# Second dense layer as three products of rounded halves, low halves of the weights in scratch memory

**Profiler page.** One profiled execution on the slowest core, in us unless ns is written; L12 is line 12 of the kernel. 1 busy time (PEld: TensorE's weight loads), 2 busy tenths in 40 slices (PEclk: granted clock), 3 DMA queues, 4 the chain that ended last, 5 costly groups with the idle time before them and its releaser, 6 DMA issues.

```text
span 1255.2 us, 23932 instructions
## 1 busy us (share of the span) xinstructions
PE 1172.6 (93%) x8096; PEld 1036.5 (83%) x8096; DVE 902.8 (72%) x1998; ACT 743.0 (59%) x1651; POOL 680.0 (54%) x714
## 2 busy tenths in 40 slices
PE   4666799999999999999999999999999999998998
PEld 2455699899799899889989979999777888887886
DVE  7999999999999998998999998600661554334400
ACT  5778788777688777778777667622114343433342
POOL 4766666545556545465655544521116776667833
PEclk9968899999999999999999999999989999999999
DMA  5232122411241321131141123051245234454100
GB/s 138 64 93 57 30 72 60 107 34 23 72 106 30 91 66 35 42 101 48 50 106 33 28 63 84 6 181 72 78 153 185 85 116 176 178 180 163 39 10 12
DMA packets 156405, 102.50 MB, mean 82 GB/s; under 512 B 86717, under 2 KB 135869, under 8 KB 156288
## 3 DMA queue, kind: packets, MB, share of 16 engines
q1 hardware_dynamic: 148784, 84.77, 23.4%
q0 software_dynamic: 4000, 11.28, 2.5%
q10 hardware_dynamic: 3504, 4.93, 1.1%
HBM read 91.50 MB, written 11.27 MB: 82 GB/s over the span
## 4 chain that ended last, share of the span: by engine, by line
PE 84%; ACT 3%; POOL 3%; issue 3%; DVE 2%; POOLq 1%; ACTq 0%; DVEq 0%; SPq 0%
PE mB L1337 24%; PE mB L1350 14%; PE oB L1414 7%; PE sB L1569 7%; PE mB L1569 6%; PE sB L1391 6%; PE tB L1450 6%; PE mB L1574 3%; PE sB L1574 3%; PE tB L1609 2%; PE oB L1435 1%; PE tB L1291 1%; PE mB L1360 1%; DVE e_lo L924 1%; PE oB L1561 1%
## 5 line engine op out<-in xcount | busy, mean ns | idle before, releaser
L878 DVE MAX8 top<-work 128x8 f32<-128x576 f32 x432 | 304.1, 746 | 0.0
L690 POOL TENSOR_TENSOR score<-score,under 128x576 f32<-128x576 f32 x144 | 185.5, 1288 | 104.8 <-ACT under L1162 104.2
L1337 PE MATMUL mB<-x_hi,w_hi 128*128 128x256 f32 (+1 forms) x768 | 235.7, 307 | 3.6 <-POOL x_lo L731 2.1
L1337 PE MATMUL mB<-x_hi,w_lo 128*128 128x256 f32 (+1 forms) x768 | 228.4, 297 | 0.0
L1337 PE MATMUL mB<-x_lo,w_hi 128*128 128x256 f32 (+1 forms) x768 | 228.3, 297 | 0.0
L890 DVE MATCH_REPLACE8 work<-top,work 128x576 f32<-128x576 f32 x288 | 211.8, 743 | 0.0
L1350 PE MATMUL mB<-hT,wo 128*128 128x256 f32 (+1 forms) x768 | 195.1, 406 | 0.0
L1350 PEld LDWEIGHTS mB<-hT,wo 128*128 128x128 f32 x768 | 142.0, 190 | 35.1
L923 DVE CAST e_hi<-e_raw 128x4096 fp32r<-128x4096 f32 x16 | 48.4, 3026 | 162.2 <-SPq L663 114.7
L725 POOL TENSOR_TENSOR hT<-hT,b_sb 128x256 f32<-128x256 f32 (+1 forms) x96 | 78.9, 823 | 133.0 <-ACT b_sb L1101 132.1
L1337 PEld LDWEIGHTS mB<-x_hi,w_hi 128*128 128x128 f32 x768 | 146.7, 191 | 4.2 <-issue 2.5
(11 more groups left out here) (183 smaller groups left out, 2407.8 us busy)
## 6 DMA issues: line engine op xcount, KB each, us to landing
e_raw<-in_moe_w_dram SPq DMA_DIRECT2D x16, 2048.0 KB, 11.7
wo<-in_moe_w_out_dram SPq DMA_DIRECT2D x32, 768.0 KB, 4.9
vsb<-in_v_dram SPq DMA_DIRECT2D x64, 128.0 KB, 2.5
qraw<-in_q_dram SPq DMA_DIRECT2D x63, 64.0 KB, 2.1
kraw<-in_k_dram SPq DMA_DIRECT2D x31, 128.0 KB, 2.5
rows_dram<-yrow ACTq DMA_DIRECT2D x15, 256.0 KB, 2.1
hT<-in_moe_w_a_dram SPq DMA_DIRECT2D x12, 256.0 KB, 3.6
hT<-in_moe_w_b_dram SPq DMA_DIRECT2D x12, 256.0 KB, 2.9
```

What stands on the lines that cost most here:

```text
L690: pool.tensor_tensor(tile_scores(m), tile_scores(m), under[:, :], ALU.subtract).then_inc(masked, 1)
L878: ins = dve.max(best8, src)
L1337: ins = pe.matmul(bank[:, 0:size], ww[:, w, kk, at], x[:, kk, 0:size], start=n == 0, stop=n == 3 * KD - 1)
```

**Old kernel.**

- time, median of 3 runs (lowest to highest): 1260.19 us (1258.74 to 1262.23)
- time of the profiled execution, its span: 1257.1 us, 1255.2 us
- busy in the span: PE, weight loads, DVE, ACT, POOL: 93%, 83%, 72%, 59%, 54%
- chain of waits, PE's share of the span: 84%
- of it the a and b units (line 1337), the y units (line 1350): 24%, 14%
- mean granted TensorE clock: 0.976 of full speed
- ScalarE's copy of one y result out of PSUM (line 1105): 403 ns
- DMA: moved, mean rate: 102.50 MB, 82 GB/s
- load of one block of w_out (768 KB), issue to landing: 4.9 us, 32 times

**Task.**

```python
# attention: batch 4, heads 8, sequence 576, head dim 64, float32
scores = scale * np.matmul(q, k.transpose(0, 1, 3, 2))
kth = np.partition(scores, -32, axis=-1)[..., -32:-31]
attn = softmax(np.where(scores >= kth, scores, -1e9))
x = attention output as (2304, 512)
# dense layer: w_a, w_b 512 x 1536, w_out 1536 x 512
a = x @ w_a
b = x @ w_b
x = a * b @ w_out
# experts: top-1 of 8, w1 512 x 1024, w2 1024 x 512
ye = np.maximum(xe @ w1[e], 0.0) @ w2[e]
out[mask] = gate_w[mask, None] * ye
```

**Modification.** The y product becomes three products of rounded halves: high w_out by high h, high w_out by low h, low w_out by high h. So the hidden tile is stored as two halves: GpSimd multiplies a by b into a ring of three tiles, ScalarE rounds it (round_h), GpSimd subtracts (lower_h), one block later. w_out too is split at the start: 12 pieces join the 24 of w_a and w_b in the same 24 slots. The high halves of w_a and w_b stay in SBUF; their low halves go to scratch memory and come back a block at a time, 256 KB for each a or b unit, through a ring of six tiles. Both halves of w_out are stored to scratch memory too and come back for each output block. The plan of the slots gives the y units a new cost; some tiles of SBUF change place. The core of the diff (the reordering of tiles in SBUF and the new semaphores' names are left out):

```diff
-        items += [(("y", c, d, f, f + 1), 0.00169 * sizes[c]) for d in range(n_d) for f in range(n_ff)]
+        items += [(("y", c, d, f, f + 1), 0.036 + 0.00127 * sizes[c]) for d in range(n_d) for f in range(n_ff)]
...
-    PIECE = FF // 3
-    PIECES = 2 * KD * 3
+    PIECE = DM
+    STEPS = FF // PIECE
+    BLOCKS = PIECE // P
+    W_PIECES = 2 * KD * STEPS
+    PIECES = W_PIECES + KF
     FIRST_SPLIT = 1
+    PIECE_SLOT = []
+    for w in range(W_PIECES):
+        PIECE_SLOT.append(FIRST_SPLIT + w)
+        if w % 2 and len(PIECE_SLOT) - w - 1 < KF:
+            PIECE_SLOT.append(FIRST_SPLIT + w)
+    CHUNKS = 2 * B
+    HALVES = 2 * KF
...
+        low_dram = nc.dram_tensor("low_dram", (HALVES, P, DM), F32).ap()
+        out_hi_dram = nc.dram_tensor("out_hi_dram", (KD, P, FF), F32).ap()
+        out_lo_dram = nc.dram_tensor("out_lo_dram", (KD, P, FF), F32).ap()
...
-        w_lo = sb1("w_lo", [P, 2, KD, FF], F32R)
-        wo = sb1("wo", [P, 2, KF, P])
+        h_hi = sb1("h_hi", [P, KF, WIDEST], F32R)
+        LOWS = 6
+        w_lo = sb1("w_lo", [P, LOWS, DM], F32R)
...
-        b_sb = sb1("b_sb", [P, B_RING, WIDEST])
-        hT = sb1("hT", [P, KF, WIDEST])
-        stage_w = hT[:, :, :].rearrange("p k c -> p (k c)")
-        STAGES = 6
-        yT = sb1("yT", [P, KD, WIDEST])
-        yrow = sb1("yrow", [TP, DM])
...
+        h_lo = sb1("h_lo", [P, KF, WIDEST], F32R)
+        wo_hi = sb1("wo_hi", [P, 2, FF], F32R)
+        wo_lo = sb1("wo_lo", [P, 2, FF], F32R)
+        B_RING = 3
+        STAGES = 6
+        late = sb1("late", [P, KD * WIDEST + DM + 2 * B_RING * WIDEST])
+        stage_w = late[:, 0:STAGES * PIECE]
+        a_from, b_from = KD * WIDEST + DM, KD * WIDEST + DM + B_RING * WIDEST
+        yT = late[:, 0:KD * WIDEST].rearrange("p (k c) -> p k c", k=KD)
+        yrow = late[:, KD * WIDEST:a_from]
+        a_sb = late[:, a_from:b_from].rearrange("p (i c) -> p i c", i=B_RING)
+        b_sb = late[:, b_from:b_from + B_RING * WIDEST].rearrange("p (i c) -> p i c", i=B_RING)
+        stage_lo = h_lo[:, :, :].rearrange("p k c -> p (k c)")
+        stage_hi = wo_hi[:, :, :].rearrange("p j n -> p (j n)")
...
+        def unit_no(unit, of):
+
+            return (2 * of_batch(unit, of) + unit[1]) * HALVES + 2 * unit[2] + "ab".index(unit[0])
+
+        def piece_of(n):
+
+            order = []
+            for w in range(W_PIECES):
+                order.append(("w", w // KD % 2, w % KD, w // (2 * KD)))
+                if w % 2 and len(order) - w - 1 < KF:
+                    order.append(("out", len(order) - w - 1))
+            return order[n]
...
+        def stored(n):
+
+            return sum(16 if piece_of(i)[0] == "w" else 32 for i in range(n % STAGES, n + 1, STAGES))
+
+        def all_stored(eng, count):
+
+            for n in range(count - STAGES, count):
+                eng.wait_ge(split_out[n % STAGES], stored(n))
+
+        def pieces_at(g, s):
+
+            return [n for n in range(PIECES) if g == 0 and PIECE_SLOT[n] == s]
+
+        def y_end(chunk, d):
+
+            batch, c = chunk // 2, chunk % 2
+            plan = PLAN_FIRST if chunk == 0 else PLAN
+            s = next(s for s in range(SLOTS) if any(u[:3] == ("y", c, d) and u[4] == KF for u in plan[s]))
+            return (batch + 1) * SLOTS + s
+
+        OUT_LOADS = {}
+        for i in range(CHUNKS * KD):
+            at = y_end((i - 2) // KD, (i - 2) % KD) + 1 if i >= 2 else A_FIRST + 1 + i
+            OUT_LOADS.setdefault((at // SLOTS, at % SLOTS), []).append(i)
...
-            def load_piece(w):
-
-                if w >= STAGES:
-                    sp.wait_ge(w_low, w - STAGES + 1)
-                src, kk, c = (w_a, w_b)[w // (3 * KD)], w // 3 % KD, w % 3
-                sp.dma_start(stage_w[:, w % STAGES * PIECE:(w % STAGES + 1) * PIECE],
-                             src[kk * P:(kk + 1) * P, c * PIECE:(c + 1) * PIECE]).then_inc(piece_in[w % STAGES], 16)
-
-            def load_wo(batch, c, d):
-                i = (2 * batch + c) * KD + d - 2
-                if i >= 0:
-                    made(sp, ("y", i // KD % 2, i % KD), i // KD // 2 + 1)
-                sp.dma_start(wo[:, d % 2, :, :], w_out[:, d * P:(d + 1) * P].rearrange("(k p) n -> p k n", p=P)
-                             ).then_inc(wo_in[d % 2], 16)
+            def load_piece(n):
+
+                if n >= STAGES:
+                    sp.wait_ge(w_low, n - STAGES + 1)
+                what = piece_of(n)
+                if what[0] == "w":
+                    _, w, kk, c = what
+                    src = (w_a, w_b)[w][kk * P:(kk + 1) * P, c * PIECE:(c + 1) * PIECE]
+                else:
+                    src = w_out[what[1] * P:(what[1] + 1) * P, :]
+                sp.dma_start(stage_w[:, n % STAGES * PIECE:(n % STAGES + 1) * PIECE], src
+                             ).then_inc(piece_in[n % STAGES], 16)
+
+            def store_piece(n):
+
+                what, at = piece_of(n), slice(n % STAGES * PIECE, (n % STAGES + 1) * PIECE)
+                sp.wait_ge(w_low, n + 1)
+                low = stage_lo[:, at].bitcast(F32).rearrange("p (j n) -> p j n", n=P)
+                if what[0] == "w":
+                    _, w, kk, c = what
+                    units = slice(2 * c * BLOCKS + w, 2 * (c + 1) * BLOCKS, 2)
+                    sp.dma_start(low_dram[units, :, kk * P:(kk + 1) * P].rearrange("j p n -> p j n"), low
+                                 ).then_inc(split_out[n % STAGES], 16)
+                else:
+                    cols = slice(what[1] * P, (what[1] + 1) * P)
+                    high = stage_hi[:, at].bitcast(F32).rearrange("p (j n) -> p j n", n=P)
+                    sp.dma_start(out_lo_dram[:, :, cols].rearrange("j p n -> p j n"), low).then_inc(split_out[n % STAGES], 16)
+                    sp.dma_start(out_hi_dram[:, :, cols].rearrange("j p n -> p j n"), high).then_inc(split_out[n % STAGES], 16)
+
+            def load_low(n):
+
+                sp.dma_start(w_lo[:, n % LOWS, :].bitcast(F32), low_dram[n % HALVES]).then_inc(low_in[n % LOWS], 16)
+
+            def load_wo(i):
+                if i >= 2:
+                    made(sp, ("y", (i - 2) // KD % 2, (i - 2) % KD), (i - 2) // (2 * KD) + 1)
+                for half, src in ((wo_hi, out_hi_dram), (wo_lo, out_lo_dram)):
+                    sp.dma_start(half[:, i % 2, :].bitcast(F32), src[i % KD]).then_inc(wo_in[i % 2], 16)
...
+                    for i in OUT_LOADS.get((g, s), []):
+                        load_wo(i)
...
-                    if g == 0 and STAGES <= s + 4 < PIECES:
-                        load_piece(s + 4)
+                    for n in pieces_at(g, s - 1):
+                        store_piece(n)
+                        if n + STAGES < PIECES:
+                            load_piece(n + STAGES)
+                    if g == 0 and s == A_FIRST // 2:
+                        all_stored(sp, PIECE_SLOT.index(s))
+                        for n in range(LOWS):
+                            load_low(n)
+                    if g == 0 and s == A_FIRST:
+                        all_stored(sp, PIECES)
+                    for unit, of in dense_units(g, s):
+                        if unit[0] in "ab" and unit_no(unit, of) + LOWS < CHUNKS * HALVES:
+                            made(sp, unit, of)
+                            load_low(unit_no(unit, of) + LOWS)
...
+            def lower_h(c, f, batch):
+
+                hidden_ready(pool, h_high, c, f, batch)
+                pool.tensor_tensor(h_lo[:, f, 0:SIZES[c]], a_sb[:, f % B_RING, 0:SIZES[c]],
+                                   h_hi[:, f, 0:SIZES[c]].bitcast(F32), ALU.subtract).then_inc(h_low, 1)
+
             def hidden(units):
 
                 for unit, g in units:
-                    if unit[0] == "b":
-                        _, c, f = unit
+                    kind, c, f = unit[:3]
+                    if kind == "b":
                         copied(pool, unit, g)
-                        pool.tensor_tensor(hT[:, f, 0:SIZES[c]], hT[:, f, 0:SIZES[c]], b_sb[:, f % B_RING, 0:SIZES[c]],
-                                           ALU.mult).then_inc(mlp_hidden, 1)
+                        pool.tensor_tensor(a_sb[:, f % B_RING, 0:SIZES[c]], a_sb[:, f % B_RING, 0:SIZES[c]],
+                                           b_sb[:, f % B_RING, 0:SIZES[c]], ALU.mult).then_inc(mlp_hidden, 1)
+                        if f > 0:
+                            lower_h(c, f - 1, of_batch(unit, g))
+                    if kind == "y" and unit[2:4] == (0, 0):
+                        lower_h(c, KF - 1, of_batch(unit, g))
...
-                    w = s - FIRST_SPLIT if g == 0 else -1
-                    if 0 <= w < PIECES:
-
-                        pool.wait_ge(w_high, w + 1)
-                        at = w % 3 * PIECE
-                        pool.tensor_tensor(w_lo[:, w // (3 * KD), w // 3 % KD, at:at + PIECE],
-                                           stage_w[:, w % STAGES * PIECE:(w % STAGES + 1) * PIECE],
```

(107 more changed lines are left out.)

**Effect.** New time over old: 1.0139, so slower.

The changed kernel takes 1277.05 us (median; 1271.78 to 1281.51) beside 1260.89 us for the kernel before in the same comparison. The ratio is 1.0139, with an interval of 1.0114 to 1.0164 (the two medians alone give 1.0128): slower by 16 to 18 us, where 26 us less were forecast. The profiled execution took 1274.04 us, its span 1272.0 us.

A forecast was written before the change was run, and what follows sets the result against it. TensorE was taken to bound the stretches where the dense layer runs, VectorE only 150 to 250 us. The sum was 1260 - 33 (TensorE spared) + 4 (VectorE near its limit) + 3 (late blocks and pieces) = 1234 us, range 1222 to 1254.

The forecast's parts named there:

- The saving on TensorE: In the dense layer's y products, three products of rounded halves replace each float32 one, sparing TensorE 18.9 + 13.9 = 33 us.
- a late last block: At each of eight chunks, the last block reaches its y product late after four steps; about 3 us with the 12 pieces.
- the pieces at the start: 12 added pieces at the start, where VectorE is full; some 3 us together with the late last blocks.
- run ahead through a ring of six: The new transfers, about 50 MB of low halves, run ahead through a ring of six; no time in the sum.
- VectorE takes 4 us of the saving: While attention runs, 25 us of the saving falls where VectorE has 6 to 7% of slack; 4 us taken off.
- The rival of 1275 us: ScalarE and GpSimd waiting at every block, or late low halves, hold 192 a and b units 0.25 us each, 48 us; slower 0.12.

**Why the prediction was wrong.**

**The saving on TensorE: right for one product, four fifths of it in the kernel.** The prediction held that three products of rounded halves cost 0.099 us less than one float32 product beside 320 tokens and 0.073 us less beside 256, 33 us for 384 products. The pace was met (one starts 0.14 to 0.15 us after the other at 320 columns), and the product's form alone, with all weights fixed, no new splitting or streaming and the old layout of the slots, made the kernel before faster by 26.5 us (ratio 0.9789). Two chunks in the middle became 6.1 and 7.3 us shorter where 8.3 us were to be expected. Where the missing 6.5 us stay is open. The Trainium skill, "FP8 and Floating Point Precision", section "TensorE Precision Notes", counts four passes through the array for true float32. By that rule, three products of one pass each are three quarters of it; the trace agrees roughly, as a float32 product beside 320 tokens took 0.539 us, 3.7 times the 0.147 us of one of rounded halves, and three of these 0.82 of it.

**The main cause: the new slot layout and what was added cost some 44 us, not 3.** This is the step that failed. The prediction sized all additions at 3 us for a late last block and the pieces at the start, put the streams at nothing since they would run ahead, and put no price on the new plan of the slots. The kernels with parts taken away measured:

| part | cost, us | measured by |
|---|---|---|
| product alone, old layout of the slots | -26.5 | 0.9789 of the kernel before |
| new cost of the y units in the plan | +10 | 0.9867 with it, 0.9789 without |
| low halves and w_out halves streamed | +13.5 | changed kernel 1.0139, halves loaded once 1.0032 |
| hidden tile rounded and subtracted | +9 | 1.0139, without 1.0068 |
| 12 pieces of w_out at the start | +5.5 | 12.3 us less without, of which 6.8 us are a shorter expert stage |
| seen only when more than one of the last three is gone | +5 to 6 | the three together some 34 us |
| sum, the changed kernel | +17 | 1.0139 |

Without the streams, the rounding and subtraction of the hidden tile and the 12 pieces the changed kernel runs at about 1241 us, that is, as the kernel before with the product and the new plan alone (1241.84 us). The 34 us between it and the changed kernel turn a gain of 16.7 us into the loss. The 10 us of the new plan were measured with the product alone; the changed kernel with the old plan was not run, but the waits that the new plan brings are in its trace, 9.8 us between 250 and 750 us.

**Streams "run ahead through a ring of six": wrong where the queue is shared with a prefetch.** During attention they cost nothing: the gain on the kernel before from the 61st to the last tile (332 to 795 us) is 5.5 us with them and 5.9 us without, with the DMA share at 0.49 and 0.13. In the last chunks they meet the first expert's 4 MB on the same DMA engines. The share stands at 0.96 from 851 to 866 us, a 256 KB load that takes 2.9 us in the median takes 13.8 us, TensorE waits 3.9 us for it, then up to 2.3 us for a half of w_out. From the last tile to the last a or b product the changed kernel loses 6.9 us, and without the streams it gains 3.0 us. Whether the queue's order or the load of the DMA engines holds the low halves up was not tried apart.

**"A late last block" and "12 pieces", 3 us together: far too small.** The longer chain (multiply, round, subtract) leaves the last block of the last chunk 3.8 us late for its y product, after attention, where nothing else fills TensorE. But that is not shown to be what the chain costs: without the rounding and subtraction this wait is gone, the tail is as long as with it, and 4.6 us are won by the 61st tile, at 332 us. How the chain costs 9 us is open. The pieces put 12 more roundings, subtractions and pairs of stores before slot 25, where GpSimd waits for the last stores. The wait is 3.8 us long with the pieces and 2.9 us without, but it ends at 151.8 us in place of 144.2: with the pieces the 31st tile is 8.7 us late, without them 1.1 us. VectorE was busy for 99.14 us of the 100 from 150 us on and fell to 94.53, with nothing in reserve to make up for a late input, and 12 us were lost by the 61st tile.

**VectorE takes 4 us of the saving: not borne out where it was tried.** It was busy 94 us of 100, and it looked like the next limit. With three of its four searches on half of the scores (84 us less work between 250 and 750 us) the kernel before took 0.9992 of its time, and the product with the new plan, put on that lighter kernel, gave only 16.2 us of the 33, with the same waits of TensorE for banks. In both kernels without the product TensorE was busy for over 495 us of the 500 from 250 us on. With the old layout of the slots, where 6.5 us are missing, a lighter VectorE was not tried.

**The plan's new cost was passed over.** The diff changes one number in the cost of a y unit, and the prediction did not price it. The a and b units now lie otherwise in the slots. TensorE then waits for ScalarE to empty a PSUM bank: 8.7 us between 250 and 750 us with the product alone, 9.8 us in the changed kernel, and none of it when the same product runs in the old layout. Two chunks in the middle took 203.4 us before, 200.2 us with the product and the new plan, 197.3 us with the product and the old plan. ScalarE's load plays a smaller part: with its exponentials halved the product and the new plan took 0.9836 in place of 0.9867, and 2.4 us were won between 332 and 795 us, where the old plan wins 7.9 us. Which slots do it was not tried one by one.

**The rival of 1275 us was the better forecast of the time, by half of its reason.** It had TensorE held up by 0.25 us at each a and b unit, through engines that wait for each other at every block or late low halves. The time came out (1.0139 is 1275.4 us), but that is in good part luck: the waits are not spread over the 192 units. They lie at the start, at a few slots of each batch and in the last two chunks, and 10 us come from the new plan, which the rival did not have.

**What to carry to other kernels.**

A saving on an engine that is 99% busy turned into waits here wherever what feeds it was not early enough. So price each added step at the places where nothing else can fill the gap, here the start and the tail, and not by the mean idle time of its engine. A cost model that lays out the slots is a part of the change, to be timed by itself; here the truer cost made a worse layout. Before a stream is put on the queue that also carries a bulk prefetch, look at the stretch in which they meet and not at the mean DMA share. And a run that leaves part of a computation out may change a later stage that depends on the data, as the expert stage did here by 6 to 7 us, so compare a mark ahead of that stage too.

**What the runs showed of the hardware.**

One of VectorE's smallest operations, a scalar added to 128 x 2 values, usually takes 0.17 us, but twice 2.4 us in the kernel before, and in the changed kernel its median rises (the view of one tile: shortest, median and longest in ns). Before:

```profile
L859 DVE TENSOR_SCALAR rec<-den x80: 142/169/2401, 39.0 to 816.3; 128x2 f32<-128x2 f32 x64, 128x1 f32<-128x1 f32 x16
```

After, with more work on GpSimd:

```profile
L968 DVE TENSOR_SCALAR rec<-den x80: 142/218/2830, 39.3 to 822.6; 128x2 f32<-128x2 f32 x64, 128x1 f32<-128x1 f32 x16
```

Its 80 calls took 24.7 us before and 33.6 us after. The Trainium skill, "SBUF — State Buffer", section "Who interferes with whom", says that VectorE and GpSimd share one pair of ports, that a VectorE instruction in a mode that uses both pairs, which this operation can enter if its operands allow it, contends for them, and that whichever comes second is blocked for the whole instruction. The longest calls fit that: each of the two in the kernel before (2.40 and 2.39 us) and of the three longest in the changed kernel (2.40, 2.83 and 2.83 us) started while GpSimd made the low half of x, which takes 2.9 to 3.0 us, and ended within 0.04 us of that instruction's end. The longer median is not shown to come from one of the added parts: without the rounding and subtraction of the hidden tile, GpSimd's 96 subtractions, it was 244 ns, and without all three parts 170 ns. Whether these 9 us cost the changed kernel any time was not tried; in the kernel before, less work on VectorE did not change the time (ratio 0.9992).

A gap was not needed for a short spell at the lower level of TensorE's clock. In the tail of the changed kernel TensorE idled for 3.9 us and from 871.8 to 875.2 us ran at a granted clock of 0.50, which is the level of 1.2 GHz, busy throughout. But the kernel before has such a spell too, after tens of us without idle time:

```profile
871.10:874.50 3.40, 3.40 (x15) 3.40 (x14) 0.00 (x0) 0.43 (x1) 0.00 (x0) 0.50 0.00 0
```

In 850 to 950 us the granted clock was 0.95 before, 0.92 in the changed kernel, and 0.91 in the kernel without all three parts, which has none of these waits. So what the new gaps cost by the clock is not shown.
